# Attention, gated feed-forward and routed experts on one core: VectorE's expert loop in two, row splits and router constants moved

**Trace summary.** How to read it: one execution, slowest core, us unless ns; L and a number is a source line. 1 busy time by engine, 2 the same in 40 slices (tenths; PEclk the granted TensorE clock), 3 DMA queues, 4 the chain that set the end, 5 groups by cost and what they waited for, 6 DMA issues and landing times.

```text
span 798.8 us, 14690 instructions
## 1 busy us (share of the span) xinstructions
PE 759.1 (95%) x4911; PEld 692.8 (87%) x4913; DVE 472.4 (59%) x944; ACT 245.2 (31%) x426; POOL 135.7 (17%) x174
## 2 busy tenths in 40 slices
PE   9998989999999999999999999999999999999940
PEld 6887888989999999999999999989898989989830
DVE  3556877667744788885668888857835324432200
ACT  2345433443432223222342322242023214221010
POOL 3569113223100000000020000000221221412100
PEclk9999999999999999999999999999999999999985
DMA  9997121221225121214532122322153321410000
GB/s 212 227 234 146 42 57 48 79 79 43 76 80 182 42 79 39 79 48 152 159 106 77 42 79 66 109 102 81 53 172 134 107 93 41 161 38 30 27 19 4
DMA packets 102134, 72.78 MB, mean 91 GB/s; under 512 B 46366, under 2 KB 87710, under 8 KB 101920
## 3 DMA queue, kind: packets, MB, share of 16 engines
q1 hardware_dynamic: 82928, 51.77, 24.4%
q0 software_dynamic: 4544, 16.33, 6.0%
q10 hardware_dynamic: 14576, 3.74, 2.7%
HBM read 63.14 MB, written 9.74 MB: 91 GB/s over the span
## 4 chain that ended last, share of the span: by engine, by line
PE 86%; issue 3%; ACT 2%; SPq 2%; DVE 2%; DMA 1%; POOL 0%; ACTq 0%; DVEq 0%; POOLq 0%
PE wide L1674 25%; PE bank L1702 18%; PE bank L2405 13%; PE bank L279 12%; PE wide L451 10%; PE wide L954 2%; PE wide L921 1%; PE bank L944 1%; DMA v_nat<-in_v_dram 1%; SPq L623 1%; PE bank L887 1%; PE wide L327 1%; ACT qkT L732 1%; PE wide L1749 1%; ACT xs L567 1%
## 5 line engine op out<-in xcount | busy, mean ns | idle before, releaser
L279 PE MATMUL bank<-xTh,expert_whl 128*128 128x384 f32 x320 | 82.4, 335 | 0.7 <-DVE hTl L2304 0.7
L2405 PE MATMUL bank<-expert_whl,hTh 128*128 128x512 f32 (+1 forms) x256 | 79.8, 392 | 2.8 <-DVE hTl L2340 2.8
L451 PE MATMUL wide<-xs,wh_up 128*128 128x384 f32 x308 | 79.1, 337 | 2.5 <-DVE v_sum L476 1.2
L1179 ACT ACTIVATE hh<-hid 128x384 fp32r<-128x384 f32 x48 | 25.2, 525 | 133.5 <-DVE hid L1340 133.5
L1674 PE MATMUL wide<-x1h,wh_up 128*128 128x384 f32 x192 | 65.1, 339 | 0.0
L1674 PE MATMUL wide<-x1h,wl_up 128*128 128x384 f32 x192 | 65.0, 339 | 0.0
L1674 PE MATMUL wide<-x1l,wh_up 128*128 128x384 f32 x192 | 65.0, 338 | 0.0
L1674 PE MATMUL wide<-x2h,wh_up 128*128 128x384 f32 x192 | 64.4, 335 | 0.2 <-DVE hid L1340 0.2
L1674 PE MATMUL wide<-x2h,wl_up 128*128 128x384 f32 x192 | 64.3, 335 | 0.0
L1674 PE MATMUL wide<-x2l,wh_up 128*128 128x384 f32 x192 | 64.2, 335 | 0.0
L451 PEld LDWEIGHTS wide<-xs,wh_up 128*128 128x128 f32 x308 | 54.8, 188 | 5.8 <-issue 2.5
(11 more groups left out here) (350 smaller groups left out, 1605.4 us busy)
## 6 DMA issues: line engine op xcount, KB each, us to landing
expert_raw<-in_moe_w_dram SPq DMA_DIRECT2D x12, 1024.0 KB, 5.6
raw_up<-in_moe_w_a_dram SPq DMA_DIRECT2D x36, 256.0 KB, 3.3
raw_up<-in_moe_w_b_dram SPq DMA_DIRECT2D x36, 256.0 KB, 3.9
raw_out<-in_moe_w_out_dram SPq DMA_DIRECT2D x36, 256.0 KB, 2.7
q_nat<-in_q_dram SPq DMA_DIRECT2D x16, 256.0 KB, 5.9
k_nat<-in_k_dram SPq DMA_DIRECT2D x29, 128.0 KB, 5.5
x_rows<-x POOLq DMA_DIRECT2D x2, 1548.0 KB, 6.7
v_nat<-in_v_dram ACTq DMA_DIRECT2D x22, 128.0 KB, 5.1
```

The lines of the kernel that those rows point to most:

```text
L279: ins = pe.matmul(self.ps_h[j % 4][:, 0:WIDE], w, self.xT[not lead][part == 1][:, t, :], start=(n == 0), stop=(n == 3 * KD - 1), skip_grou ...
L451: last = pe.matmul(ps[:, 0:HALF], w[par][:, at], xs[:, X_OF[n], part, c, :], start=(start and last is None), stop=(stop and c == 1 and w i ...
L1179: act.activation(hh[par][:, half * HALF:half * HALF + HALF], hid[half][:, :], ACT.Copy).then_inc(s_hh, 1)
L2405: ins = pe.matmul(ps, a, w, start=(first and made == 0), stop=(last and made == 3 * len(left) - 1))
```

**Starting point.**

| what | value |
|---|---|
| time, median of 3 (lowest to highest) | 801.45 us (799.96 to 803.2) |
| profiled execution: time, span | 800.62 us, 798.8 us |
| TensorE busy | 759.1 us (95%) |
| VectorE / ScalarE / GpSimd busy | 472.4 / 245.2 / 135.7 us |
| TensorE busy in 28 to 98 us (attention) | 65.32 of 70 us |
| TensorE busy in 98 to 109 us (first block) | 9.14 of 11 us |
| TensorE busy in 109 to 757 us | all but 1.6 us |
| VectorE in the chain at 756.98 and 760.45 us (issue) | 3.35 and 3.34 us |
| ScalarE idle ahead of an attention copy | 2.91 us |

**Reference program.**

```python
# decayed causal attention: q, k, v (4, 8, 576, 64)
scores = (q @ k.T) / sqrt(64)
ret = (scores * Dmat) @ v            # Dmat[h, i, j] = gamma[h] ** (i - j) for i >= j, else 0; no softmax
x = ret.transpose(0, 2, 1, 3).reshape(2304, 512)
# gated feed-forward, d_ff 1536
x = ((x @ w_a) * (x @ w_b)) @ w_out
# one of 8 experts for each row, d_ff 1024
logits = x @ w_gate + modality_bias[modality_id]
e_idx = argmax(logits); gate = softmax(logits)[e_idx]
out[rows of e] = gate * (relu(x[rows of e] @ w1[e]) @ w2[e])
```

**Change tried.** Five things change. VectorE's loop over expert units and single tiles becomes one loop over units and then one over single tiles. ScalarE's high splits of the rows stand behind the copies of the tails and ahead of the round's output copy; their rounds, those of the low splits, and the rounds of GpSimd's row sums are laid out anew. The router constants are made in the first block of the second group. VectorE's low split of the second group's rows stands at the end of a block instead of near its start. Five areas of on-chip memory, with the second group's rows (X2T holds their high part, FREE the low part), the gate weights and the raw expert weights, start 32 bytes later.

```diff
     X, SPARE, X_LAST, RAW, W, SCRATCH, X2_ODD, X2T, GATE, FREE, SMALL, X2 = (
-        0, 43008, 49152, 73728, 92160, 110592, 129024, 141408, 153696, 170080, 188544, 195072)
+        0, 43008, 49152, 73728, 92160, 110592, 129024, 141440, 153728, 170112, 188576, 195072)
...
-    SPLIT_HIGH = {2: (X11,), 4: (X21,), 8: (X22,), 9: (T3,), 10: (T1, T2), 11: (T4,)}
-    SPLIT_LOW = {3: (X11,), 5: (X21,), 9: (X22,), 10: (T3,), 11: (T1, T2), 12: (T4,)}
+    SPLIT_HIGH = {2: (X11,), 4: (X21,), 8: (X22,), 9: (T1,), 10: (T3,), 11: (T2,), 12: (T4,)}
+    SPLIT_LOW = {2: (X11,), 4: (X21,), 8: (X22,), 10: (T3,), 11: (T1,), 12: (T2, T4)}
...
     def row_sums(pool, n):
         (x11, x12), (x21, x22) = halves
-        if n == 12:
+        if n == 11:
             pool.wait_ge(s_xh, 2 * PAIRS - 2)
             pool.tensor_tensor(x_sums[T1][:, :, :], x12, x11, ALU.subtract).then_inc(s_t, 1)
+        if n == 12:
             pool.wait_ge(s_xh, 2 * PAIRS)
             pool.tensor_tensor(x_sums[T3][:, :, :], x22, x12, ALU.subtract).then_inc(s_t, 1)
         if n == 13:
             pool.wait_ge(s_t, 1)
             pool.tensor_tensor(x_sums[T2][:, :, :], x22, x_sums[T1][:, :, :], ALU.subtract).then_inc(s_t, 1)
+        if n == 14:
             pool.wait_ge(s_t, 3)
             pool.tensor_tensor(x_sums[T4][:, :, :], x21, x_sums[T2][:, :, :], ALU.subtract).then_inc(s_t, 1)
...
                 if m:
                     copy_tails(m, 3 * m + 3)
+                for i in SPLIT_HIGH.get(n, ()):
+                    block_high(act, i)
...
                 last.then_inc(s_xh, 1)
-            for i in SPLIT_HIGH.get(n, ()):
-                block_high(act, i)
...
                 low_first(Fi, par, 0)
-                setup()
                 return
...
-            if where == "middle" and par == 1:
-                second_rows((f - 1) // 2 - 1, (f - 1) // 2)
             strassen["add_c22"](dve, Fi, B)
...
             split_down(Fi, Fp, par)
+            if where == "middle" and par == 1:
+                second_rows((f - 1) // 2 - 1, (f - 1) // 2)
...
                     finish_tile(g - 1, 5)
+                    if g == 1:
+                        setup()
...
+    def each_unit_by_itself(eng, units, total, whole, single):
+        with eng.Fori(1, UNITS) as u:
+            with eng.If(u < units):
+                whole(u)
+        with eng.Fori(1, UNITS) as u:
             with eng.If(u >= units):
                 with eng.If(u * OPEN < total):
                     single(u)
...
-        each_unit(dve, units, total, unit, rest)
+        each_unit_by_itself(dve, units, total, unit, rest)
```

More of the change, by code:

```diff
@@ L1372, in second_rows, with strassen_step @@
                               ALU.subtract).then_inc(s_x1l, 1)
-        def strassen_step(Fi, Fp, par, where, f, setup):
+        def strassen_step(Fi, Fp, par, where, f):
             if where == "first":
@@ L1587, in step @@
                 if first:
-                    strassen_step(Fi, Fp, par, where, f, setup)
+                    strassen_step(Fi, Fp, par, where, f)
                     return
@@ L2134, in each_unit @@
                     single(u)
+    def each_unit_by_itself(eng, units, total, whole, single):
[3 more added lines that the diff above has]
+        with eng.Fori(1, UNITS) as u:
+            with eng.If(u >= units):
+                with eng.If(u * OPEN < total):
+                    single(u)
     def next_expert(eng, t, split):
```

**Effect.** Change in run time: -3.4%.

The kernel takes 774.15 us (median of 4, 773.6 to 775.77) against 801.09 us for the kernel before: a ratio of 0.966 (95% interval 0.964 to 0.969), 27 us less. The span of the profiled execution falls from 798.8 to 771.7 us.

The account below looks back on a forecast made before the run. TensorE was taken to bound the kernel nearly everywhere, busy 759.1 of 798.8 us. Terms 3.3 + 1.2 + 1.5 + 0.5 = 6.5 us took 801.45 to about 795, part of the shorter tail's chance to 793; range 776 to 799.

Parts of the forecast that it names:

- the loop's term in the sum: VectorE's expert loop split in two, at the change to single tiles: 1 to 3 us more or less, counted as 0.
- the chance of the shorter tail: After the last store: if VectorE runs out the empty turns there, split loops make them cheap, time about 780 us.
- The rival to slower: Ahead of the single tiles: some nine skipped turns, two far jumps each, 30 to 60 us, about 835 us; slower 0.13.
- The count of 0 for this spot: Change to single tiles, where TensorE waits 2.8 us for VectorE: two loops might cost 1 to 3 us or save it.
- Row splits in the attention stage: Four rounds from 59.82 to 82.53: moving ScalarE's splits removes about 3.2 us, 0.6 in an earlier round; 3.3 counted.
- a fuller VectorE: Attention stage: VectorE and GpSimd have more to fit in, so 3.3 us counted in all for the row splits.
- Router constants: Start of the feed-forward: TensorE's wait of 1.2 us for VectorE, late by these constants, goes.
- Rows 32 bytes later: Second group's up products, 65.1 us against the third's 64.4: 1.5 to 2 us at most over six kinds, 1.5 counted.
- Second group's low splits at the end of a block: Second group's splits moved behind the sums: perhaps 0.5 us gained.

**Why the prediction was wrong.**

The forecast was 793 us with a range of 776 to 799; the kernel takes 774.15 us.

**The main cause, which the sum left out.** The forecast counted nothing in its sum for splitting VectorE's expert loop, and this part alone makes the kernel 20 us faster: 779.75 against 800.2 us, the kernel before with nothing but the two loops. Put back into the kernel after, the single loop takes it from 774.15 to 794.58 us. The time was lost where no engine works: the last store is issued at 773.31 us and the span of the kernel before ended at 798.8, 25.5 us later. In that time VectorE ran through the three turns of its loop that had no tiles left. In each it visits three places of its code, the loop's start, the test behind the units and the loop's end, and each visit waits about 3.35 us for code. With two loops a turn has two places, no code is fetched, and a skipped turn takes 0.68 to 0.75 us. The span then ends 4.9 us behind the last store.

The Trainium skill (Runtime: NRT & Kernel Launch, Instruction fetch mechanics) states that a taken branch whose target is not in the two pages of code that an engine holds forces a fetch before it can go on. The traces agree: 58 code packets with one loop and 19 with two, and a skipped turn of two places that fetches nothing.

**The forecast named this and priced it at a chance.** It said that some engine runs out empty turns for over 20 us, and that if this was VectorE the time falls to about 780. The step that failed was leaving it at "if": the loop's term in the sum was 0, the chance of the shorter tail took the forecast only from 795 to 793, and the term measured 20 us. The trace of before could have settled it. VectorE's last operation ends at 768.27 us. Two far jumps of this loop stand in the chain with 3.35 and 3.34 us. Three empty turns with three jumps each at 3.35 us make 30.2 us and end at 798.5, against a span of 798.8. ScalarE, whose loop has the same shape, ends its last copy only at 772.3, from where nine such jumps would end at 802.5, behind the span. The code fetches behind the last store come in the rhythm 1, 2, 2 packets, which fits a turn of three places. Two more runs, which change VectorE's loop alone, confirm it. With two turns fewer the kernel took 782.25 us and fetched ten packets less. With one loop whose empty turns jump over everything at once, and so visit two places, it took 781.39 us, where 791 us would have followed if each long jump cost a fetch.

**The rival to slower, each skipped turn of two loops costing two far jumps and the time being 835 us.** Its own terms, nine turns with two jumps of 3.35 us, give 60 us. It was wrong for the same reason: a loop that goes to and fro between two places keeps both. Nine such turns stood ahead of the single tile, as forecast, but VectorE's way there took 6.8 us instead of 7.2, and TensorE's wait fell only from 2.8 to 2.4 us. The count of 0 for this spot was right.

**Row splits in the attention stage, moved into ScalarE's wait ahead of a round's output copy: forecast 3.3 us.** Right: that part alone gave 2.9 us (2.0 to 3.8), and TensorE's rounds run at 4.87 us up to the one that starts at 77.86. The forecast had counted 3.2 us for four rounds and 0.6 for an earlier one; the chain before has two earlier rounds that are longer, by 0.6 and 0.7 us. What it took off for a fuller VectorE is there too: in the kernel after two low splits stand in one round of VectorE, and TensorE waits 0.7 and 0.6 us for the first low weights. By the traces the splits give 3.8 us up to the first product of the feed-forward.

**Router constants, for which VectorE was late and TensorE waited: forecast 1.2 us.** The mechanism was right: moved alone they gave 2.2 us, and the interval of 0.8 to 3.7 has the forecast in it. The trace has the size nearer 1.7 us: the first full block ends 15.9 us behind the last attention products instead of 17.6. The wait of 1.2 us that the trace names was not the whole of the delay.

**Rows 32 bytes later: forecast 1.5 us, for the second group's up products.** That placement matters was right; the size was 1.0 us: moved alone, the areas take the second group from 151.53 to 150.53 us. The up products of a block go only from 8.48 to 8.43 us, against 8.34 in the third group, which is 0.6 us over twelve blocks. The other 0.4 us come from the down products (4.12 to 4.09), which the forecast did not name. It had taken nearly the whole difference between the groups, 1.7 us over twelve blocks by the chain and 2.2 by the busy times of the profile's page, for the placement's; most of it has another cause, which stays open.

**Second group's low splits at the end of a block: forecast 0.5 us.** Not borne out and not refuted: a single execution gave 800.5 us, and the 0.4 us that its trace has less in the first group cannot be told from the scatter of up to 0.3 us a block that every trace shows.

Without the loop the forecast's terms, 6.5 us, stand against 794.58 us measured for the change without its loops, where the same series had 800.2: 5.6 us. That this is so close is partly luck, since the router constants were put too low and the placement too high. The parts by themselves, 20.4, 2.9, 2.2 and 1.0 us, make 26.5 of the 27 us.

**What to carry to other kernels.**

Where a loop has a fixed number of turns and skips the ones it does not need, ask for each engine when it leaves its last turn, not when it does its last work: here a span that ended 25 us behind the last store, with little but code packets in the DMA view, was such a loop. Count the places of code that a skipped turn visits. Two far places were free here and three cost 3.35 us each; a second loop, one test ahead of all others, or, where the largest count allows it, a tighter bound remove it (here 18 to 20 us each). Where skipped turns stand ahead of work, nest them so that one test passes several: that took TensorE's wait for VectorE from 2.4 us to 0.3.

**What was not expected of the hardware.**

A return to the start of a loop can cost twice the usual fetch: the same jump took VectorE 6.52 us ahead of the second unit and 3.35 us ahead of the single tile, both in the kernel before. The longer one stands at the same place, with 6.2 to 6.5 us, in six other kernels with VectorE's single loop. What it is made of was not tried.

TensorE's granted clock fell behind its wait ahead of the single tile in some executions and not in others. The windows of the kernel after, and of the same kernel once more (us, busy us of TensorE, its weight loads, VectorE, ScalarE and GpSimd, then the granted clock, DMA share, GB/s):

```profile
756.00:759.00 3.00, 1.94 (x9) 1.77 (x10) 0.69 (x1) 0.00 (x0) 0.00 (x0) 0.89 0.00 0
759.00:762.00 3.00, 3.00 (x9) 2.29 (x9) 0.69 (x1) 0.60 (x1) 0.00 (x0) 0.54 0.00 0
```

```profile
756.00:759.00 3.00, 1.74 (x10) 1.50 (x11) 0.69 (x1) 0.00 (x0) 0.00 (x0) 1.00 0.00 0
759.00:762.00 3.00, 3.00 (x14) 2.29 (x13) 0.69 (x1) 0.60 (x1) 0.00 (x0) 1.00 0.00 0
```

TensorE had stood for 2.4 us in both. With the clock near its lower level (0.54 of 2.4 GHz; the level is 1.2) for some 3 us it made 9 products where it otherwise makes 14. From the end of VectorE's last output copy to the last store it took 17.3 us instead of 15.8. The kernel before had 16.3, with the clock at 1.00 and a wait longer by 0.4 us. So the slower clock cost 1.5 us, and less the 0.4 us of shorter wait this is the 1.1 us that the profile after lost at the end.

Twelve traces of this case have a wait of 2.4 to 3.1 us there. Behind it the granted clock was 0.50 to 0.61 over 3 us of the view in seven of them and stayed at 1.00 in five. In the two kernels with nested turns, where the wait is 0.3 us, it stayed at 1.00. So the nested turns may save more than the wait; the times here do not tell that apart.

ScalarE keeps a single loop of the same shape and shows no such cost: in the kernel after its last copy ends at 765.77, it has the same three empty turns, and the span ends at 771.7, where nine jumps of 3.35 us would have ended at 796. Why its turns stay cheap, whether because its code is shorter or lies otherwise, was not tried.
